# Key Grams and query Grams of a delta-rule kernel: one product of 128 columns, or two of 64 at separate places of a group

### What is the reference?

```python
for t in range(S):
    y[:, :, t] = einsum('bhd,bhde->bhe', q[:, :, t], state)
    v_old = einsum('bhde,bhd->bhe', state, k_n[:, :, t])
    state = state + bt * einsum('bhd,bhe->bhde', k_n[:, :, t], v[:, :, t] - v_old)
x = y as (B * S, 384)
x = ((x @ w1) * (x @ w2)) @ w3 @ w_out
h = x @ w_in                      # then softmax gate, layer norm and gain
out = layernorm(h * softmax(h)) * g_ln @ wo2
```

### What was edited?

- The keys lie in a buffer of their own (`kt`), the queries in another (`z`). A key Gram and a query Gram are separate products of 64 columns, `gram` and `p_gram` count them apart, and each fills one of the two banks that `gbank` had joined.
- In the first half of group n the key Grams of group n+1 stand where the Grams stood, tiles 0 and 1 together at the first place, then tile 2, then tile 3. The query Grams of tiles 0 and 1 follow before the second `apply_inverse`; those of tiles 2 and 3 come in the second half (`tt == 1`), behind `fill(1, 0)`.
- ScalarE keeps the Grams of tiles 0 and 1 together, ahead of `keep_u`. VectorE masks (`keep_pt`) tiles 0 and 1 behind `system_rows`, tile 2 behind product (1, 0) and tile 3 behind product (1, 2).
- The columns of the queries, and so the outputs, are in order of time at the second place too: the mask for it changes, and its output goes out in one DMA instead of four.

```diff
-        kqs = buf("kqs", [P, 2, TPG, 3, H, C])
+        kt = buf("kt", [P, 2, TPG, H, C])
+        z = buf("z", [P, 2, 2, TPG, H, C])
...
-        w3s = [flat(kqs[:, 1, t, 0:2, :, :]) for t in range(TPG)]
+        def pair(view):
+            return view.rearrange("p t h c -> p (t h c)").rearrange("p (c n) -> p c n", n=P)
+
+        w3s = [pair(t[:, 2 * tt:2 * tt + 2]) for tt in range(2) for t in (kt[:, 1], z[:, 1, 0])]
...
-        gbank = ps[:, 2:4, :].rearrange("p b (h c) -> p (b h) c", c=P)
+        gbank = [ps[:, 2 + j, :].rearrange("p (h c) -> p h c", c=C) for j in range(NP)]
...
             def load_kq(n, tt):
                 for bb in range(2):
-                    r = loaded_rows(bb)
-                    for part in range(2):
-                        sp.dma_start(kqs[r, n % 2, 2 * tt:2 * tt + 2, part * (1 + bb), :, :],
-                                     kq[n, bb, 0:r.stop - r.start, tt, :, part]).then_inc(kq_in[n % 2][tt], 16)
+                    sp.dma_start(kt[state_rows(bb), n % 2, 2 * tt:2 * tt + 2, :, :],
+                                 keys[n, bb, :, tt]).then_inc(kt_in[n % 2][tt], 16)
+                for bb in range(2):
+                    sp.dma_start(z[loaded_rows(bb), n % 2, bb, 2 * tt:2 * tt + 2, :, :],
+                                 queries[n, bb, 0:D + 16 * bb, tt]).then_inc(q_in[n % 2][tt], 16)
...
-                    m = mask[64 * bb + HB * place:64 * bb + HB * (place + 1), 1, :].rearrange("p (b c) -> p b c", c=HB)
+                    m = mask[64 * bb + HB * place:64 * bb + HB * (place + 1), 1, :]
                     const(pool.affine_select(out=m, in_=m, compare_op=ALU.is_gt, fill=0.0,
-                                             base=2 * HB * place, pattern=[[-2 * HB, 2], [1, HB]],
-                                             channel_multiplier=-1))
+                                             base=HB * (place - 1), pattern=[[1, C]], channel_multiplier=-1))
...
-            def masked(par, tile, bank):
+            def keep_pt(n, par, tile, bank):
+
+                dve.wait_ge(p_gram, TPG * n + tile + 1)
                 for bb in range(2):
                     r = u_rows(bb)
-                    ins = dve.tensor_tensor(kqs[r, par, tile, 1 + bb, :, :], bank[r],
+                    ins = dve.tensor_tensor(z[r, par, bb, tile, :, :], bank[r],
                                             mask[r, tile % NP, :].unsqueeze(1).to_broadcast([C, H, C]), ALU.mult)
                 ins.then_inc(pt_made, 1)
-
-            def keep_first_pt(tile):
-                dve.wait_ge(p_gram, tile + 1)
-                masked(0, tile, first_p[tile])
-
-            def keep_pt(n, par, tile):
-                dve.wait_ge(gram_kept, TPG * n + tile + 1)
-                masked(par, tile, gbank[:, :, C:P])
...
                 product_of(0, 0)
-                if ahead:
-                    keep_pt(n + 1, nxt, 0)
                 product_of(0, 1)
-                if ahead:
-                    keep_pt(n + 1, nxt, 1)
                 right_hand2(n, 0)
                 product_of(0, 2)
-                if ahead:
-                    keep_pt(n + 1, nxt, 2)
                 product_of(0, 3)
                 if ahead:
-                    keep_pt(n + 1, nxt, 3)
                     system_rows(n + 1)
+                    for g in range(NP):
+                        keep_pt(n + 1, nxt, g, gbank[g])
                 product_of(0, 4)
...
                 product_of(1, 0)
                 if ahead:
+                    keep_pt(n + 1, nxt, NP, gbank[0])
+                if ahead:
                     below_first(n + 1, EB, EB, 0)
                 product_of(1, 1)
                 right_hand2(n, 1)
                 if ahead:
                     first_products(n + 1, 0, 0, 1)
                 product_of(1, 2)
+                if ahead:
+                    keep_pt(n + 1, nxt, NP + 1, gbank[1])
                 if ahead:
                     first_sums(n + 1, 0, 0, 1)
...
             def keep_gram(n, tile):
-                keep_diagonal(n, tile, gbank)
-                keep_corner(n, tile, gbank)
+                keep_diagonal(n, tile, gbank[tile % NP])
+                keep_corner(n, tile, gbank[tile % NP])
...
                     a_of(0)
                     if early and n > 0:
-                        keep_gram(n + 1, 0)
+                        for tile in range(NP):
+                            keep_gram(n + 1, tile)
                     keep_u(q, 0, u1_done, u1_kept)
                     if early and n == 0:
-                        keep_gram(n + 1, 0)
+                        for tile in range(NP):
+                            keep_gram(n + 1, tile)
                     a_of(1)
                     if early:
-                        keep_gram(n + 1, 1)
+                        keep_gram(n + 1, 2)
                     a_of(2)
                     if early:
-                        keep_gram(n + 1, 2)
+                        keep_gram(n + 1, 3)
                     a_of(3)
                     keep_u(q, 1, u2_done, u2_kept)
-                    if early:
-                        keep_gram(n + 1, 3)
                     a_of(4)
...
-            def first_grams(part, tile, bank, done):
+            def key_gram(par, tile, bank):
                 for h in range(H):
                     for bb in range(2):
                         r = state_rows(bb)
-                        ins = pe.matmul(bank[u_rows(bb), h, :], kqs[r, 0, tile, 0, h, :],
-                                        kqs[r, 0, tile, part * (1 + bb), h, :], start=True, stop=True)
-                ins.then_inc(done, 1)
-
-            def grams(n, tile):
-                par = n % 2
-                i = TPG * n + tile
-                pe.wait_ge(kq_in[par][tile // 2], 64 * ((n + 1) // 2))
-                pe.wait_ge(gram_kept, i)
-                pe.wait_ge(pt_made, i if i > TPG else 2)
-                if tile == 0 and n >= 2:
-                    pe.wait_ge(x_low, i - TPG)
-                pe.sem_inc(pe_passed, 1)
+                        ins = pe.matmul(bank[u_rows(bb), h, :], kt[r, par, tile, h, :], kt[r, par, tile, h, :],
+                                        start=True, stop=True)
+                ins.then_inc(gram, 1)
+
+            def query_gram(par, tile, bank):
                 for h in range(H):
                     for bb in range(2):
                         r = state_rows(bb)
-                        ins = pe.matmul(gbank[u_rows(bb), h, :], kqs[r, par, tile, 0, h, :],
-                                        kqs[r, par, tile, 0:2 + bb:1 + bb, h, :], start=True, stop=True)
-                ins.then_inc(gram, 1)
+                        ins = pe.matmul(bank[u_rows(bb), h, :], kt[r, par, tile, h, :], z[r, par, bb, tile, h, :],
+                                        start=True, stop=True)
+                ins.then_inc(p_gram, 1)
+
+            def next_key_gram(n, tile):
+                i = TPG * (n + 1) + tile
+                pe.wait_ge(kt_in[(n + 1) % 2][tile // 2], 32 * ((n + 2) // 2))
+                if tile >= NP:
+                    pe.wait_ge(gram_kept, i + 1 - NP)
+                elif n == 0:
+                    pe.wait_ge(pt_made, tile + 1)
+                else:
+                    pe.wait_ge(x_low, i - TPG - 1)
+                pe.sem_inc(pe_passed, 1)
+                key_gram((n + 1) % 2, tile, gbank[tile % NP])
+
+            def next_query_gram(n, tile):
+                i = TPG * (n + 1) + tile
+                pe.wait_ge(q_in[(n + 1) % 2][tile // 2], 32 * ((n + 2) // 2))
+                if tile < NP:
+                    pe.wait_ge(gram_kept, i + 1 + NP)
+                else:
+                    pe.wait_ge(x_low, i + 1 - TPG - NP)
+                pe.sem_inc(pe_passed, 1)
+                query_gram((n + 1) % 2, tile, gbank[tile % NP])
...
+                pe.wait_ge(pt_made, TPG if n == 0 else q + 1)
...
-                if tt == 0 and ahead:
-                    pe.wait_ge(gram_kept, TPG * (n + 2))
-                    pe.wait_ge(pt_made, TPG * (n + 2))
+                if ahead:
+                    pe.wait_ge(pt_made, q + TPG + 1)
                 else:
                     pe.wait_ge(x_low, q - 1)
...
                     fill(tt, 0)
                     if early and n > 0:
-                        grams(n + 1, 0)
+                        for tile in range(NP):
+                            next_key_gram(n, tile)
+                    if ahead and tt == 1:
+                        for tile in range(NP, TPG):
+                            next_query_gram(n, tile)
                     if tt == 0:
                         pe.wait_ge(inverse, n + 1)
                     apply_inverse(n, par, tt, 0, rhs, u1_done)
                     if early and n == 0:
-                        grams(n + 1, 0)
+                        for tile in range(NP):
+                            next_key_gram(n, tile)
                     fill(tt, 1)
                     if early:
-                        grams(n + 1, 1)
```

(86 more changed lines are left out.)

### What does the profiler show before the change?

The page is one execution under the profiler, slowest core; times in us unless marked ns, Lnnn a source line. Parts: engine busy times, 40 slices in busy tenths (PEclk is TensorE's granted clock), DMA queues, the critical chain, the costliest instruction groups (busy, mean ns, idle before and its releaser), DMA issues.

```text
span 772.7 us, 21207 instructions
## 1 busy us (share of the span) xinstructions
PE 741.6 (96%) x9012; PEld 664.5 (86%) x9012; DVE 451.2 (58%) x759; ACT 339.5 (44%) x704; POOL 66.6 (9%) x97
## 2 busy tenths in 40 slices
PE   7998898999999999899999999999999999999997
PEld 6666698998899899899999988888899999999987
DVE  1974973984695498378522444442456666656663
ACT  5636326333534433544244434443444444444443
POOL 2333200110020020002000000000000001000000
PEclk9999999999999999999999999999999999999999
DMA  9980360153036035104111494540000000000001
GB/s 260 322 260 13 102 180 21 41 148 95 24 95 168 17 87 149 56 30 118 43 37 43 164 285 151 160 140 1 0 22 23 22 22 23 23 20 20 21 22 31
DMA packets 41898, 66.87 MB, mean 87 GB/s; under 512 B 4312, under 2 KB 26968, under 8 KB 41816
## 3 DMA queue, kind: packets, MB, share of 16 engines
q1 hardware_dynamic: 38648, 59.00, 26.3%
q10 hardware_dynamic: 3168, 6.65, 2.6%
HBM read 46.76 MB, written 18.87 MB: 85 GB/s over the span
## 4 chain that ended last, share of the span: by engine, by line
PE 80%; DVE 9%; ACT 6%; issue 4%; DMA 2%; DVEq 0%
PE ps L1472 19%; PE ps L542 13%; PE ps L506 13%; PE ps L519 12%; PE ps L1376 5%; PE ps L1485 4%; ACT gd L1196 3%; PE ps L1388 3%; PE ps L531 3%; DVE kqs L918 2%; PE ps L1430 2%; ACT a L1204 2%; PE ps L1441 2%; PE ps L1360 1%; PE ps L1405 1%
## 5 line engine op out<-in xcount | busy, mean ns | idle before, releaser
L1264 ACT COPY asb<-ps 128x256 f32<-128x256 f32 x96 | 35.7, 372 | 151.4 <-PE ps L1472 150.6
L1078 DVE TENSOR_TENSOR msb<-asb,ps 128x256 f32<-128x256 f32 x96 | 39.7, 414 | 71.2 <-ACT asb L1264 66.7
L918 DVE TENSOR_TENSOR kqs<-ps,mask 64x512 f32<-64x512 f32 x48 | 33.0, 687 | 73.3 <-ACT a L1204 72.8
L542 PE MATMUL ps<-woh,uth 128*128 128x384 f32 x192 | 64.8, 337 | 0.5 <-DVE utl L459 0.5
L542 PE MATMUL ps<-woh,utl 128*128 128x384 f32 x192 | 64.5, 336 | 0.0
L542 PE MATMUL ps<-wol,uth 128*128 128x384 f32 x192 | 64.3, 335 | 0.0
L1472 PE MATMUL ps<-xh,w1h 128*128 128x256 f32 x288 | 57.4, 308 | 6.2 <-DVE msb L1078 6.2
L459 DVE TENSOR_TENSOR utl<-ps,uth 128x512 fp32r<-128x512 f32 x48 | 31.1, 686 | 48.2 <-ACT uth L349 48.2
L335 ACT ACTIVATE e<-ps,stats 128x1024 f32<-128x1024 f32 x24 | 26.8, 1116 | 67.3 <-DVE stats L425 67.3
L506 PE MATMUL ps<-mh,w34h 128*128 128x512 f32 x144 | 56.0, 389 | 0.0
L506 PE MATMUL ps<-ml,w34h 128*128 128x512 f32 x144 | 56.0, 389 | 0.0
(11 more groups left out here) (157 smaller groups left out, 1621.1 us busy)
## 6 DMA issues: line engine op xcount, KB each, us to landing
m_dram<-msb SPq DMA_DIRECT2D x42, 256.0 KB, 2.1
mrest<-m_dram SPq DMA_DIRECT2D x36, 256.0 KB, 5.8
kqs<-in_kq SPq DMA_DIRECT2D x20, 256.0 KB, 7.0
kqs<-in_kq SPq DMA_DIRECT2D x24, 192.0 KB, 5.7
vs<-in_vtok SPq DMA_DIRECT2D x6, 768.0 KB, 10.2
ks<-in_ktok SPq DMA_DIRECT2D x5, 768.0 KB, 6.2
mfirst<-m_dram SPq DMA_DIRECT2D x12, 256.0 KB, 6.1
out<-wst SPq DMA_DIRECT2D x12, 192.0 KB
```

What stands on the lines that cost most here:

```text
L542: ins = pe.matmul(ob[s], xx[:, j, k, :], w[:, 4 * j + k, :], start=(j == 0 and k == 0 and p == 0), stop=(j == 1 and k == 3 and p == 2))
L918: ins = dve.tensor_tensor(kqs[r, par, tile, 1 + bb, :, :], bank[r], mask[r, tile % NP, :].unsqueeze(1).to_broadcast([C, H, C]), ALU.mult)
L1078: dve.tensor_tensor(msb[:, f // 2 % 2, f % 2, :], asb[:, f % 2, :], bbank[f % 2], ALU.mult).then_inc(product, 1)
L1264: act.copy(asb[:, f % 2, :], abank[f % 2]).then_inc(a_kept, 1)
```

### What were the times without the change?

| | |
|---|---|
| time, median of 3 (us) | 774.33 (771.61 to 778.02) |
| profiled execution, time / span (us) | 774.38 / 772.7 |
| TensorE busy, weight loads busy (us) | 741.6 (96%), 664.5 (86%) |
| VectorE, ScalarE, GpSimd busy (us) | 451.2 (58%), 339.5 (44%), 66.6 (9%) |
| mean granted TensorE clock, share of full | 0.999 |
| chain that ended last | PE 80%, DVE 9%, ACT 6%, issue 4%, DMA 2% |
| DMA over the span | 66.87 MB, mean 87 GB/s |

### What was expected?

TensorE was taken as the limit where the change acts, with short, named idle time. The sum was 774.3 - 13.3 + 1.5 + 4 - 2 = 764.5 us, rounded to 765, with 8 chances in 10 for 760 to 771.

### Did it help?

Change in run time: -0.38%.

The kernel after takes 770.3 us in the median of 20 executions (769.06 to 775.24), the kernel before 773.57 us, also of 20. The ratio is 0.9962, with a 95% interval of 0.9948 to 0.9977: faster by 0.2 to 0.5%, where over 1% was forecast. The profiled execution took 769.96 us (span 768.2 us), that of before 774.38 (772.7).

What follows compares the result with a forecast made beforehand.

Steps and rivals of the forecast that it cites:

- The single output DMA is worth nothing.: At the output transfer of the second place: one DMA instead of four changes the time by nothing.
- The price of a split Gram: On TensorE: key and query Gram apart cost 1.97 us per tile against 1.9 joined, 1 to 2 us more over 20 tiles.
- The mask waits: Before 15 of the 20 Grams of later groups: TensorE no longer waits for VectorE's mask, minus 13.3 us.
- The new wait for u: At cross_half: ScalarE keeps two tiles before copying u, about 1.0 us in each of four groups, plus 4.
- The waits for products: At the units: VectorE starts system rows earlier, so some of 6.2 us of waiting goes, minus 2 us.
- its way to 778 us: Second half: two masks and two query Grams delay VectorE's work 2 to 3 us in five groups; slower by over 1% 0.05.

### Why was the prediction wrong: the steps on the output DMA and on the price of a Gram?

The forecast was 765 us (760 to 771), faster by over 1%. The time is inside the range, the gain is a third of it: 0.38% (773.57 to 770.3).

- **The main cause of the outcome.** TensorE no longer waits for VectorE's mask between Grams, 13.3 us before and nothing after, and with the new costs subtracted its last matmul starts 8.2 us earlier in the profiled executions. The end of the kernel comes only 4.5 us earlier, because from ScalarE's last copy to the end it takes 7.4 us with one output DMA where it took 3.7 with four. With four DMAs put back alone the changed kernel took 766.95 us (0.990 of the kernel before, 0.9869 to 0.993); with one DMA put into the kernel before alone that took 777.45 us and not 773.86.
- **The step that failed:** "The single output DMA is worth nothing." No reason stood beside it. It is a term of plus 3.7 us at the very end, where no matmul covers it. A transfer of two batches by 64 rows kept two of the 16 DMA engines busy (share 0.13, 29 to 51 GB/s). The kernel before could have told it: the output of its first place goes out in that form and shows the same share, 0.13. Two DMAs of 64 rows each reached 0.70 and 177 GB/s, with a tail of 3.4 us. The Trainium skill, "DMA: Bandwidth & Descriptors", section "Why a DMA increments its semaphore by 16 and not by 1", says that the number of engines is the largest up to 16 that divides the slowest dimension of both patterns; for 2 batches against 128 partitions that gives 2. The trace agrees: 0.13 of 16 is 2.
- **The price of a split Gram was too low, the second term that failed.** Key and query Gram apart were put at 1.97 us for each tile, from four tiles in a row, against 1.9 for the joined one: 1 to 2 us in all. In the groups the Grams of the 20 tiles kept TensorE busy for 39.3 us before and 43.3 us after, 4.0 us more. Four tiles never run in a row there: two together take 2.0 us and one alone 1.1, each to the start of what follows. The total of the Grams over the whole kernel, 50.3 us before and 51.5 after, hides it, since a block of 128 small matmuls in the opening went from 7.1 to 4.2 us.
- **The mask waits were right:** minus 13.3 us forecast, and 13.3 measured.
- **The new wait for u was right:** ScalarE keeps two tiles before it copies u, and `cross_half` needs u: four waits of about 1.0 us, 4 in all; measured 4.0 us in four waits (three of 1.2 and one of 0.5). With u copied between the two Grams alone the kernel took 766.71 us (0.991, 0.9878 to 0.9941), and the wait was gone.
- **The waits for products came out in the sum, and not everywhere.** VectorE was to start the system rows earlier, and minus 2 us was forecast. In the groups with Grams they went from 4.9 to 2.8 us, and later in the kernel from 1.4 to 2.0. In the first group they grew, from 2.5 us in two waits to one of 2.8, which stands behind a mask that the change moved there. The forecast named that danger, two masks and two query Grams in the second half, as its way to 778 us. It came true in the first group. The second half of that group lost 3.2 us of the lead, 2.0 of them for the query Grams. With the masks moved later in that group alone the half took 28.8 us instead of 32.6, and the kernel 767.93 us.
- **What the sum left out.** This table follows TensorE through the two profiled executions: how much longer (+) or shorter (-) each stretch is after the change, in us, from the start of its first matmul to the start of the next stretch's.

| stretch | forecast | measured |
|---|---|---|
| opening, up to the first `apply_inverse` | 0 | -1.2 |
| groups 0 to 4 | -9.8 | -7.5 |
| group 5 and the dense stages, up to the last matmul | 0 | +0.6 |
| from the start of the last matmul to the end | 0 | +3.7 |
| all | -9.8 | -4.5 |

In groups 0 to 4 TensorE's idle time fell by 10.6 us. Forecast terms make 11.4 of it (the mask minus 13.3, u plus 4.0, products minus 2.1); not in the sum were 2.3 us more of "issue" gaps inside blocks of small matmuls and 1.5 us of waits for ScalarE's copy of y, which went. Its busy time rose by 3.1: 4.0 for the Grams and about 1.1 for a stretch of 3.4 us at half clock (in a run without it the same half was that much shorter), less some 2 us that are not accounted for. The opening became shorter although 2.2 us of waiting for keys gave way to 3.3 us of waiting for weights. The medians differ by 3.3 us and not by 4.5; single executions of the changed kernel lie between 769.06 and 775.24 us, and how gaps and clock share that is not settled.

### What carries over to other kernels?

A DMA that is made simpler is not made cheaper. Look at the outermost dimension on both sides, and give rows, not a pair of batches, to the engines; this matters most for the last transfer, which nothing covers. When a buffer is split so that two engines stop waiting for each other, price the order of work on the third one: here four microseconds were lost because ScalarE kept two tiles ahead of the copy that TensorE needed, and 3.6 came back when one of them was kept behind it. When a block of small matmuls is split, price the pieces at the length at which they will run: four tiles in a row are cheaper for each tile than one or two. And compare the end of the last matmul as well as the end of the span: where they differ, the loss is in the tail.

### What did the runs show of the hardware?

- **Two engines for a transfer of 2 x 64 rows.** 192 KB from 128 partitions went at 29 to 51 GB/s with a DMA share of 0.13, in both kernels; the same rows in DMAs of 64 or 32 rows went at 177 and 132 GB/s at their best. The output of the other place was sent as 2 x 64 rows in every kernel here; what it costs was not tried, and neither was whether the last transfer also waited for it.
- **VectorE beside GpSimd.** (Lengths on GpSimd are rough.) A VectorE product of 128x1024, both inputs in SBUF, took 3.29 us where GpSimd was already scaling v (2.76 us), and 1.23 us where it was not. A longer one (128x2048) took 2.29 us and, where it began inside the scaling, 3.00 to 3.03 us. The loss is nearly the time that both ran: 2.1 of 2.2 us, and 0.7 of 0.9 us. Where VectorE's product began first, it kept its 1.23 us and a copy of GpSimd beside it took 1.60 us instead of 0.64. In these rows the engine that came second paid. A reduction, which reads one input from SBUF, took 1.22 us with GpSimd's scaling beginning inside it, and the scaling kept its 2.8 us. The Trainium skill, "GPSIMD Engine Reference", section "1. Specifications", says that VectorE's instructions with two SBUF inputs contend with GpSimd for its SBUF interface; these rows agree.
- **The clock around short idle times.** In the changed kernel idle times of TensorE of 2.1 us (opening) and 2.8 us (first group) came with 3.4 us at half clock (1.2 GHz), which began 1.3 us behind the first and 0.5 us before the end of the second. At the second place three profiled executions with 2.8 to 3.1 us idle had the fall and one with 2.8 did not. In the opening 2.1 to 2.5 us idle had it in three executions and 2.6 us in another did not; the kernel before had none behind 2.2 us, and with one output DMA, where its opening has idle times of 0.5 and 1.4 us, it had 6.8 us at half clock. So the length of a single idle time does not tell whether the fall comes. In the first group a drop cost about 1.1 us.
- **The mean clock of a run also counts its tail.** After, the mean is 0.992 and before 0.999, and about 0.003 of the difference comes from the longer tail: the clock was halved from 763.3 us on, where TensorE had nothing left to do, its last matmul having ended at 760.2. A lower mean is not by itself time lost.
- **A gap named "issue" at a fixed place.** Within the second of the first two key Grams of group 0, after 50 of 64 instructions, TensorE stood still for 0.7, 3.2, 1.2, 0.7 and 2.8 us in the five kernels with split Grams. With the gaps of 3.2, 1.2 and 2.8 us came 3.4 us or more at half clock, with those of 0.7 none. No wait of the program lies there. What it is was not tried.
